# Attention sinks of the first key tiles taken from the tiles themselves, and sink values in one f32r pass over stacked parts

**Profiler page.** One profiled execution on the slowest core, in us unless ns is written; L12 is line 12 of the kernel. 1 busy time (PEld: TensorE's weight loads), 2 busy tenths in 40 slices (PEclk: granted clock), 3 DMA queues, 4 the chain that ended last, 5 costly groups with the idle time before them and its releaser, 6 DMA issues.

```text
span 1385.8 us, 21528 instructions
## 1 busy us (share of the span) xinstructions
PE 1358.2 (98%) x7415; PEld 1208.2 (87%) x7416; DVE 702.8 (51%) x1310; ACT 450.7 (33%) x871; POOL 423.1 (31%) x595
## 2 busy tenths in 40 slices
PE   8999989999999999999999999999999999999997
PEld 7999678888887899988889999888899999888896
DVE  8886572242645544544444554544444554444453
ACT  6887441241433431322222231312222232212221
POOL 3111021112403550514334160514324160523431
PEclk9999999999999999999999999999999999999999
DMA  6450362130301111110111011110111111110111
GB/s 125 102 113 32 131 224 95 45 121 31 122 0 31 31 31 46 47 31 31 30 30 30 30 30 45 45 30 30 30 30 30 33 33 43 42 31 30 30 45 45
DMA packets 96879, 73.34 MB, mean 53 GB/s; under 512 B 45472, under 2 KB 78272, under 8 KB 96832
## 3 DMA queue, kind: packets, MB, share of 16 engines
q1 hardware_dynamic: 92560, 62.20, 14.9%
q0 software_dynamic: 3904, 10.52, 2.2%
q10 hardware_dynamic: 368, 0.02, 0.0%
HBM read 62.48 MB, written 10.23 MB: 52 GB/s over the span
## 4 chain that ended last, share of the span: by engine, by line
PE 70%; DVE 1%; POOL 1%; issue 0%; ACT 0%; POOLq 0%; DVEq 0%; ACTq 0%
PE ps L2141 37%; PE ps L2116 32%; PE ps L2061 0%; POOL w_lo L738 0%; PE ps L2047 0%; DVE h_lo L1577 0%; ACT w_hi L977 0%; DVE mix L1552 0%; DVE t_u L1589 0%; POOLq L58 0%; PE ps L2070 0%; DVE t_c L1603 0%; POOL out_dram L807 0%; DVE t_u L1608 0%; DVE row_sum L1541 0%
## 5 line engine op out<-in xcount | busy, mean ns | idle before, releaser
L2116 PE MATMUL ps<-x_hi,w_hi 128*128 128x384 f32 x896 | 301.2, 336 | 2.9 <-DVE t_u L1589 1.6
L1619 DVE SCALAR_TENSOR_TENSOR acc<-ps,mix,acc 128x512 f32<-128x512 f32 x180 | 135.0, 751 | 329.3 <-PE ps L2141 329.2
L2141 PE MATMUL ps<-w_hi,h_hi 128*128 128x512 f32 x768 | 300.2, 391 | 0.0
L2116 PE MATMUL ps<-x_hi,w_lo 128*128 128x384 f32 x896 | 299.9, 335 | 0.0
L2116 PE MATMUL ps<-x_lo,w_hi 128*128 128x384 f32 x896 | 299.8, 335 | 0.0
L2141 PE MATMUL ps<-w_hi,h_lo 128*128 128x512 f32 x768 | 299.7, 390 | 0.0
L2141 PE MATMUL ps<-w_lo,h_hi 128*128 128x512 f32 x768 | 299.6, 390 | 0.0
L738 POOL TENSOR_TENSOR w_lo<-w_raw,w_hi 128x256 fp32r<-128x256 f32 x224 | 157.3, 739 | 87.2 <-ACT w_hi L977 87.2
L2116 PEld LDWEIGHTS ps<-x_hi,w_hi 128*128 128x128 f32 x896 | 168.2, 188 | 6.1 <-DVE t_u L1589 2.5
L2141 PEld LDWEIGHTS ps<-w_hi,h_hi 128*128 128x128 f32 x768 | 144.2, 188 | 33.1 <-DVE h_lo L1577 5.3
L2141 PEld LDWEIGHTS ps<-w_hi,h_lo 128*128 128x128 f32 x768 | 144.2, 188 | 30.5
(11 more groups left out here) (306 smaller groups left out, 1742.5 us busy)
## 6 DMA issues: line engine op xcount, KB each, us to landing
w_raw<-in_moe_w_dram SPq DMA_DIRECT2D x64, 256.0 KB, 2.9
w_raw<-in_moe_w_dram SPq DMA_DIRECT2D x16, 1024.0 KB
first_raw<-in_moe_w_dram SPq DMA_DIRECT2D x4, 1024.0 KB, 8.4
stage_a<-in_moe_w_dram SPq DMA_DIRECT2D x4, 1024.0 KB, 5.4
stage_b<-in_moe_w_dram SPq DMA_DIRECT2D x4, 1024.0 KB, 7.4
y_rows_dram<-y_blk POOLq DMA_DIRECT2D x14, 256.0 KB
q_raw<-in_q_dram SPq DMA_DIRECT2D x12, 256.0 KB, 3.3
k_raw<-in_k_dram SPq DMA_DIRECT2D x12, 256.0 KB, 4.2
```

Of the source, the lines that this page charges most:

```text
L1619: dve.scalar_tensor_tensor(out=acc[:, m, :], in0=ps[:, 4 + t % 3, :], scalar=mix_flat[:, bass.ds(e + m * (E + 1), 1)], in1=acc[:, m, :], o ...
L2116: last = pe.matmul(ps[:, bank, 0:CT], w_part[:, j, w, ks], x_part[:, x, k, cols], start=(opens and k == 0 and h == 0), stop=(k == 1 and h ...
L2141: last = pe.matmul(ps[:, 4 + t % 3, :], h_part[j][:, a, t // 3, ts], w_part[:, 2 * j + a, :], start=(j == 0 and a == 0 and n == 0), stop=( ...
```

**Timings so far.**

| what | value |
|---|---|
| median of three runs | 1387.85 us (1385.99 to 1389.59) |
| span of the profiled execution | 1385.8 us |
| TensorE busy | 1358.2 us, 98% |
| VectorE / ScalarE / GpSimd busy | 702.8 / 450.7 / 423.1 us |
| chain that ended last, TensorE | 70%, of it L2141 37% and L2116 32% |
| L2141, 512 columns, f32r | 3 x 768 matmuls |
| granted TensorE clock, 0 to 160 us | 1.00 |
| 120 to 140 us: PE / DVE / ACT busy | 19.28 / 11.12 / 12.03 us |
| 0 to 20 us: PE / DVE / ACT busy | 17.10 / 15.26 / 10.33 us |

**Task.**

```python
B, H, S, D = 2, 8, 768, 64            # n_sink = 4, window = 128
scores = (1.0 / np.sqrt(D)) * np.matmul(q, k.transpose(0, 1, 3, 2))
pos = np.arange(S)
is_sink = pos[None, :] < int(n_sink)
rel = pos[:, None] - pos[None, :]
keep = is_sink | ((rel >= 0) & (rel < int(window)))
scores = np.where(keep, scores, -1000000000.0)
a = np.exp(scores - np.max(scores, axis=-1, keepdims=True))
a = a / (np.sum(a, axis=-1, keepdims=True) + 1e-09)
x = np.matmul(a, v)                   # then: layer 1 (one expert a row), layer 2 (all 8 experts)
```

**Modification.** For j = 0 only the tile's own keys are multiplied, masked, transposed and multiplied with values; for j = 0 and 1 the sinks are kept by the mask inside the key tiles, and the four separate sink columns are dropped. For j = 2 to 5 (16 of 24 steps) the sink probabilities are stored three times by GpSimd (rounded, rounded, remainder), transposed together into 96 rows, and multiplied in one f32r matmul with stacked sink values (rounded, remainder, rounded) in place of an f32 matmul. The stacked values are made once by two more DMAs and two VectorE instructions. The values are read from `v_all`; `v_use` and its copies are gone.

```diff
+        def with_sinks(s):
+            return s >= 0 and (s // 2) % JT >= 2
+        def columns(s):
+            j = (s // 2) % JT
+            return PART if j == 0 else WIN if j == 1 else CW
+        def key_tiles(s):
+            return 1 if (s // 2) % JT == 0 else 2
...
+            for n in range(1, 3):
+                pool.dma_start(v_sink[32 * n:32 * n + HH * SINKS, :, :, :], v_sink[0:HH * SINKS, :, :, :]) \
+                    .then_inc(sink_values_copied, 16)
...
-                    pool.tensor_tensor(v_use[:, t, :], v_all_flat[:, bass.ds(lin(i, 2 * DM, t * DM), DM)], ones_row,
-                                       ALU.mult).then_inc(v_ready, 1)
...
+                    pool.tensor_tensor(third(0), p_sink, ones_sink, ALU.mult).then_inc(sink_highs, 1)
+                    pool.tensor_tensor(third(1), p_sink, ones_sink, ALU.mult)
+                    pool.wait_ge(sink_highs, sinks_to(s))
+                    pool.tensor_tensor(third(2), p_sink, third(0), ALU.subtract).then_inc(sinks_packed, 1)
...
-                    last = act.activation(pr[:, c % 2, l, :], sc[:, c % 2, l, :], ACT.Exp,
+                    last = act.activation(pr[:, c % 2, l, 0:n], sc[:, c % 2, l, 0:n], ACT.Exp,
...
+            def split_sink_values():
+                flat = [x.rearrange("p b u n -> p (b u n)") for x in (v_stack[:, :, :, :], v_sink[:, :, :, :])]
+                dve.wait_ge(sink_values_copied, 32)
+                dve.tensor_copy(flat[0][0:96, :], flat[1][0:96, :]).then_inc(sink_values_rounded, 1)
+                dve.wait_ge(sink_values_rounded, 1)
+                dve.tensor_tensor(flat[0][32:32 + HH * SINKS, :], flat[1][32:32 + HH * SINKS, :],
+                                  flat[0][32:32 + HH * SINKS, :], ALU.subtract).then_inc(sink_values_split, 1)
...
-                            pe.matmul(ps[:, 2 * par + h, a * WIN:(a + 1) * WIN], q_part[rows, par, a, :],
-                                      k_part[rows, 2 * half + a, :, :].rearrange("p t n -> p (t n)"),
+                            last = pe.matmul(ps[:, 2 * par + h, a * WIN:a * WIN + keys * PART], q_part[rows, par, a, :],
+                                             k_part[rows, 2 * half + a, 0:keys, :].rearrange("p t n -> p (t n)"),
...
-                    for t in range(2):
-                        pe.transpose(ps[:, 4 + l // 2, ((l % 2) * 2 + t) * PART:((l % 2) * 2 + t + 1) * PART],
+                    for t in range(key_tiles(s)):
+                        last = pe.transpose(ps[:, 4 + l // 2, ((l % 2) * 2 + t) * PART:((l % 2) * 2 + t + 1) * PART],
...
-                pe.matmul(ps[:, 7, 0:HH * D], sinkT[:, par, :], v_sink[:, (2 * i + tile) // JT, half, :],
-                          start=True, stop=False, skip_group_check=True)
+                if sinks:
+                    pe.matmul(ps[:, 7, 0:HH * D], sinkT[0:96, par, :], v_stack[0:96, m // JT, half, :],
+                              start=True, stop=False, skip_group_check=True)
```

More of the change, by code:

```diff
@@ L168, in attention_moe_moe @@
         v_all = take("v_all", [PART, TILES, DM])
-        v_use = take("v_use", [PART, 2, DM])
         qT = take("qT", [PART, 2, 2, PART])
@@ L178, in attention_moe_moe @@
         pT = take("pT", [PART, 2, HH * 2 * PART])
-        sinkp = take("sinkp", [PART, 2, HH * SINKS])
-        sinkT = take("sinkT", [PART, 2, PART])
+        sinkp = take("sinkp", [PART, 2, 3, 2 * HH * SINKS], f32r)
+        sinkT = take("sinkT", [PART, 2, PART], f32r)
         negmax = take("negmax", [PART, 2, HH])
@@ L189, in attention_moe_moe @@
         v_sink = take("v_sink", [PART, B, 2, HH * D])
+        v_stack = take("v_stack", [PART, B, 2, HH * D], f32r)
         rel = take("rel", [PART, 2, WIN])
@@ L290, in attention_moe_moe @@
         sinks_packed = sem("sinks_packed")
+        sink_highs = sem("sink_highs")
+        sinkp_zeroed = sem("sinkp_zeroed")
+        sink_values_copied = sem("sink_values_copied")
+        sink_values_rounded = sem("sink_values_rounded")
+        sink_values_split = sem("sink_values_split")
         p_transposed = sem("p_transposed")
@@ L299, in attention_moe_moe @@
         sinks_zeroed = sem("sinks_zeroed")
-        v_ready = sem("v_ready")
         before_filled = sem("before_filled")
@@ L441, in tile_of, with sinks_to @@
             return (u % 2) * (TILES // 2) + t
+        def with_sinks(s):
+            return s >= 0 and (s // 2) % JT >= 2
+        def sinks_to(s):
+            return sum(with_sinks(x) for x in range(s + 1))
+        def columns(s):
[3 more added lines that the diff above has]
+            return 1 if (s // 2) % JT == 0 else 2
         def head_of(half, l):
@@ L609, in _ @@
             pool.iota(sink_iota[:, :, :], [[0, HH], [1, SINKS]], base=0, channel_multiplier=0, **imprecise)
-            pool.memset(v_use[:, 1, :], 0.0)
             pool.memset(ones[:, :], 1.0).then_inc(consts_ready, 1)
@@ L642, in _ @@
                         .then_inc(sink_values_loaded, 16)
+            pool.wait_ge(sink_values_loaded, 16 * B * HH)
+            for n in range(1, 3):
+                pool.dma_start(v_sink[32 * n:32 * n + HH * SINKS, :, :, :], v_sink[0:HH * SINKS, :, :, :]) \
+                    .then_inc(sink_values_copied, 16)
             for c in range(2):
                 pool.dma_start(y_rows_dram[N + c:N + c + 1, :], zero[0:1, :]).then_inc(y_buffer_free[c], 16)
[L646 to L658, removed]
-                for t in range(2):
[L660 to L664, removed]
-                    pool.tensor_tensor(v_use[:, t, :], v_all_flat[:, bass.ds(lin(i, 2 * DM, t * DM), DM)], ones_row,
-                                       ALU.mult).then_inc(v_ready, 1)
-                    pack(lin(i, 4, 2 * t + 2), 1)
@@ L670, in _, with third @@
[L670 to L673, removed]
+            pool.wait_ge(sinkp_zeroed, 1)
+            for s in range(STEPS):
+                if with_sinks(s):
+                    pool.wait_ge(exp_done, s + 1)
+                    p_sink = pr[:, s % 2, :, WIN:CW]
+                    ones_sink = ones[:, 0:HH * SINKS].rearrange("p (l s) -> p l s", l=HH)
+                    def third(n):
+                        return sinkp[:, s % 2, n, 0:HH * SINKS].rearrange("p (l s) -> p l s", l=HH)
+                    if s >= 2 and with_sinks(s - 2):
+                        pool.wait_ge(p_transposed, s - 1)
+                    pool.tensor_tensor(third(0), p_sink, ones_sink, ALU.mult).then_inc(sink_highs, 1)
+                    pool.tensor_tensor(third(1), p_sink, ones_sink, ALU.mult)
+                    pool.wait_ge(sink_highs, sinks_to(s))
+                    pool.tensor_tensor(third(2), p_sink, third(0), ALU.subtract).then_inc(sinks_packed, 1)
@@ L842, in exps @@
                     act.wait_ge(p_transposed, lin(i, 4, c - 1))
+                n = columns(4 * i + c)
                 for l in range(HH):
-                    last = act.activation(pr[:, c % 2, l, :], sc[:, c % 2, l, :], ACT.Exp,
+                    last = act.activation(pr[:, c % 2, l, 0:n], sc[:, c % 2, l, 0:n], ACT.Exp,
                                           bias=negmax[:, c % 2, l:l + 1], scale=SCALE,
@@ L850, in p_evacuate @@
                 act.wait_ge(p_transposed, lin(i, 4, c + 1))
-                act.activation(pT[:, c % 2, :], banks(4, 2), ACT.Copy).then_inc(pT_ready, 1)
+                n = key_tiles(4 * i + c) * PART
+                act.activation(pT[:, c % 2, :].rearrange("p (l n) -> p l n", l=HH)[:, :, 0:n],
+                               banks(4, 2).rearrange("p (l n) -> p l n", l=HH)[:, :, 0:n], ACT.Copy).then_inc(pT_ready, 1)
             for c in range(4):
@@ L1120, in _ @@
             dve.memset(k_sink[:, :, :, :], 0.0).then_inc(sinks_begun, 1)
-            dve.memset(sinkT[:, :, :], 0.0)
+            dve.memset(sinkp[:, :, :, :].bitcast(f32), 0.0).then_inc(sinkp_zeroed, 1)
             dve.memset(ks_hi[:, :, 1, :].bitcast(f32), 0.0)
@@ L1153, in cap_near_sinks @@
                 link(dve.scalar_tensor_tensor(out=okj[:, par, :], in0=keyi[:, par, :], scalar=scal[:, 4 + par:5 + par],
-                                              in1=okay[:, par, :], op0=ALU.is_ge, op1=ALU.mult))
+                                              in1=okay[:, par, :], op0=ALU.is_lt, op1=ALU.max))
                 link(dve.tensor_scalar(cap[:, par, :], okj[:, par, :], KEEP - MASKED, MASKED, ALU.mult, ALU.add))
@@ L1159, in _ @@
             qk_lo(0, 0)
[L1161 to L1167, removed]
             qk_lo(0, 1)
@@ L1177, in mask_max @@
                 par = c % 2
[L1178 to L1183, removed]
+                if with_sinks(4 * i + c):
+                    dve.tensor_tensor(sc[:, par, :, WIN:CW], ps[:, 6, 0:4 * SINKS].rearrange("p (l s) -> p l s", l=HH),
+                                      sinkcap[:, :, :], ALU.min).then_inc(sinks_masked, 1)
+                j, n = (2 * i + c // 2) % JT, key_tiles(4 * i + c) * PART
+                caps = cap[:, j if j < 2 else 2 + j % 2, 0:n]
+                dve.tensor_tensor(sc[:, par, :, 0:n],
```

(90 more changed lines are left out.)

**Forecast.** TensorE was taken to bound steady attention steps, ScalarE the second batch's first tiles, with VectorE work counted in the first batch's fill. Savings of 5.6 + 4.4 + 2.5 = 12.5 us gave 1375.4 us, range 1370.5 to 1380.5.

**After the run.** New time over old: 0.9914, so faster.

| | before | after |
|---|---|---|
| median | 1387.68 us of four runs (1385.99 to 1389.59) | 1375.33 us of four runs (1371.67 to 1377.53) |
| ratio | | 0.9914, 95% interval 0.9901 to 0.9927 |
| profiled execution: time, span | span 1385.8 us | 1373.39 us, span 1371.8 us |
| TensorE busy | 1358.2 us | 1342.6 us |
| VectorE / ScalarE / GpSimd busy | 702.8 / 450.7 / 423.1 us | 697.7 / 446.3 / 413.9 us |

The forecast was 1375.4 us. The two traces say that the attention ends 13.4 us earlier (139.59 - 126.18), and the routing behind it keeps that distance (163.47 - 150.07 = 13.4). The spans differ by 14.0 us (1385.8 - 1371.8), so 0.6 us lie behind the attention. The last products of the attention's probabilities with the values start at 139.59 us before, so the attention takes some 10 us more of the span than the 130 us named above.

What follows compares the result with a forecast made beforehand.

Steps and rivals of the forecast that it cites:

- TensorE sets the pace of a steady step, so a cheaper sink product pays in full: Attention steps j = 2 to 5: TensorE falls from 5.13 to 4.78 us, above ScalarE's 4.4; 16 steps save 5.6 us.
- In the second batch's first tiles ScalarE takes over: Second batch, j = 0 and 1: ScalarE rules once TensorE's work shrinks; 1.5 and 0.7 us saved a step, 4.4 in all.
- The fill of the first batch gives 2.5 us net: First batch, pipeline filling: halved VectorE masks and maxima and a vanished wait, less added sink-value splitting, save 2.5 us net.
- the wait that falls away: First batch's fill: the wait for the masked sink scores disappears; counted within the 2.5 us net, with no separate size.
- the split of the sink values: First batch's fill: splitting the sink values adds about 2 us of VectorE, counted against the saving.
- A lower clock as the way to the other side: Attention: TensorE's idle gaps lower the granted clock; time 1389 us; chances 0.09 within 0.3%, 0.03 slower.
- GpSimd's longer chain: Sink steps, alternative to the clock drop: GpSimd's chain stands in each by 0.9 us; 16 give back 14 us, 1389 us.

**Why the prediction came out right, and where its terms did not.**

The measured outcome is 12.35 us (1387.68 to 1375.33), 0.86%, and its cause is less work in the attention for the engine that sets the pace of each stretch: the attention ends 13.4 us earlier by the traces, and what follows keeps that distance. Some 8 us of it come where TensorE had set the pace, 4.5 from sixteen cheaper sink products and 3.6 from the second batch's four shortened steps; 4.9 come in the fill of the pipeline, where VectorE rules; and 1.0 at the end, where a freed copy of GpSimd had stood in the way (the first scores started 0.6 us later, which goes off again). The forecast said 12.5 us. The total is right to 0.1 us, and that is luck twice over. Three of its terms are off, with errors of both signs. And the median of 1375.33 is a time that no execution had: two took 1371.7 and 1373.4 us, two 1377.3 and 1377.5 at a lower mean clock. The two traced executions, both at a mean clock of 0.996, differ by 14.0 us in their spans (1385.8 and 1371.8). That is what the change is worth at equal clock, 1.5 us more than forecast.

**TensorE sets the pace of a steady step, so a cheaper sink product pays in full.** Right, with the product sized too cheap. The step went from 5.13 to 4.84 us with TensorE still busy all of it. With the product alone put back to f32 the step was 5.12 us, the attention behind the fill 4.1 us longer for 15 products and, at equal clock, the kernel 4.6 us slower. The saving for each product was forecast as 0.35 us and is 0.28: the forecast halved the time of a 512-column product to 0.11 us for the new one, which takes 0.23 from start to start where the old one took 0.46; its transpose gave another 0.08, and the small sink scores became 0.04 us longer. 16 products give 4.5 us where 5.6 were forecast.

**In the second batch's first tiles ScalarE takes over, at 4.4 us (j = 1) and 3.6 us (j = 0) a step, which saves 4.4 us.** Mis-sized, and the engine named was the wrong one. The stretch saves 4.69 us, of which four sink products are 1.1, so the first tiles give 3.6 us. The steps in it last 4.52, 4.52, 3.51 and 4.18 us. In the 4.52 us steps ScalarE stands idle 0.66 us for TensorE's transposes of q and k, and TensorE waits 0.20 us for VectorE's divided rows (`x_rows`) in one and 0.31 us for ScalarE's copy of the transposed keys in the other. These are a loop through one PSUM bank, bank 7, which holds first the products with the values and then the transposed q and k. Its lap can be read in the changed kernel's timelines; TensorE's sink product and value products, VectorE's division, TensorE's transpose, ScalarE's copies out, and the next lap:

```profile
66.74 0.39 PE L1819 MATMUL ps<-v_stack,sinkT 96*128 96x256 f32 x1
66.97 1.90 PE L1826 MATMUL ps<-v_all,pT 128*128 128x64 f32 x16
```

```profile
68.90 0.17 DVE L1212 TENSOR_SCALAR rden<-psums 128x4 f32<-128x4 f32 x1
69.32 0.42 DVE L1217 TENSOR_TENSOR x_rows<-ps,rden 128x256 f32<-128x256 f32 x1
```

```profile
70.55 0.38 ACT L840 ACTIVATE qT<-ps 128x256 f32<-128x256 f32 x1 [0.66 <-PE ps L1733]
70.83 0.38 ACT L842 ACTIVATE kT<-ps 128x256 f32<-128x256 f32 x1
```

From 66.74 to the next sink product at 71.26 the lap is 4.52 us, and nothing that was removed in these two steps lies on it, since their own, shorter products with values come later, in the 3.51 and 4.18 us steps. In the 4.18 us step VectorE works without a pause (its operations follow each other from 78.87 to 85.58 us), so there it is VectorE that holds TensorE up. With the missing tile multiplied again the stretch was 1.6 us longer, with separate sinks in its two j = 1 steps 1.7 us. The loop itself rests on the traces; no run moved the products to another bank.

**The fill of the first batch gives 2.5 us net.** This is the step that failed most. From the first scores to the ninth the kernel saves 5.2 us, of which one sink product is 0.3: 4.9 us, twice the forecast. VectorE is the engine that rules there: it is busy 19.38 of the 20 us from 20 to 40 us, and was 17.06 before. From the first scores to the ninth its busy time (the third of the busy times below) fell by 2.5 us and its idle time by 2.7, which together are the 5.2 us (the stretch before, then after):

```profile
10.54:49.24 38.70, 35.94 (x333) 33.03 (x333) 33.80 (x77) 30.88 (x96) 6.99 (x17) 1.00 0.54 109
```

```profile
11.10:44.58 33.48, 29.96 (x282) 26.95 (x281) 31.31 (x71) 28.78 (x96) 4.17 (x13) 1.00 0.65 128
```

The forecast counted the halved masks and maxima (1.22 to 0.68 us, four of them, 2.2 us), the wait that falls away and the split of the sink values (0.68 + 1.21 = 1.9 us, as forecast). It left out that one operation of the mask preparation (`okj`) falls from 1.26 to 0.48 us, where a copy of GpSimd had run beside it (0.8 us; behind this paragraph stand the copy and the operation before, then the operation after), and that the sinks' small operations are gone from four steps (about 0.28 us from start to start each, 1.1 us): 2.2 + 0.8 + 1.1 - 1.9 = 2.2 of the 2.5 us less of busy time. The other 2.7 us are idle time of VectorE that closed up, more than the one wait of 2.0 us from which the forecast took its share. With the missing tile multiplied again the fill was 3.3 us longer, some of it by a lower clock, and with the j = 1 steps' separate sinks alone 1.5 us longer, of which 1.0 is a wait for the sink keys.

```profile
18.60 1.22 POOL L665 TENSOR_TENSOR v_use<-v_all,ones 128x512 f32<-128x512 f32 x1
```

```profile
18.84 1.26 DVE L1153 SCALAR_TENSOR_TENSOR okj<-keyi,scal,okay 128x256 f32<-128x256 f32 x1
```

```profile
16.92 0.48 DVE L1169 SCALAR_TENSOR_TENSOR okj<-keyi,scal,okay 128x256 f32<-128x256 f32 x1
```

**What was not in the sum.** The tail gave 1.0 us: the last packing of the sinks no longer waits behind a copy. The start of the first scores was 0.56 us later in this trace. Adding up, 4.5 + 3.6 + 4.9 + 1.0 - 0.6 = 13.4 us, the attention's measured gain. These are parts of a timeline and not prices of its causes: the parts put back one by one (the f32 product 4.1 us for 15 of 16, the missing tile 4.9, the j = 1 sinks 3.2, the copies 4.1 with some 1.1 of it by the clock) come to more than 13.4 us even without the j = 0 sinks, which no run put back alone. And totals are a coarser measure than the stretches: what lies behind the last value products took 1246.2 us before and 1245.6 after, but 1244.3 to 1249.9 in the variants, which don't touch it.

**A lower clock as the way to the other side.** It was named, with GpSimd's longer chain, at 14 us. GpSimd's chain of three stores stayed hidden: TensorE's steady steps show no wait for it. The clock is real and smaller. The changed kernel's four runs were 1371.7, 1373.4, 1377.3 and 1377.5 us, with mean granted clocks of 0.997, 0.996, 0.991 and 0.991. With idle time of 0.6 and 1.7 us on TensorE in the fill, the profile of the kernel with the f32 product, which is the same up to that point, shows half clock for 17 us, and that execution was 5.7 us slower than the other three of its kernel (1383.7 against 1378.0). With dummy transposes in those gaps four runs lay within 1372.5 to 1374.1 us. So 1.7 us of the 14.0 are missing in the median, and some 4 to 5 us in an execution with the lower clock; that it is this drop in the fill is likely but not shown, since the drop was not seen in a profile of the changed kernel, only in its variants. The kernel before spreads with its clock too, over 1385.7 us (0.997) to 1390.9 us (0.993) in nine runs, so a drop alone is not new with the change. The Trainium skill, "TensorE: Matmul & The Clock Gate", Part 1, says that the moment at which the clock first rises under steady matmuls varies from run to run. The drops in these runs vary likewise: two kernels with the same work up to that point, one at 1.00 and one at 0.50.

**The freed copies of GpSimd.** The forecast gave them no price. Put back in the kernel with the dummy transposes, with the same one-column operation ahead of each as the kernel before had, they left the steady steps at 4.84 us but made the attention 4.1 us longer: 1.7 in the fill, 1.1 by a drop of the clock that the copies aren't shown to cause, 1.1 in the tail. The trace before shows them at two places: 0.8 us in the mask preparation, and in the tail, where TensorE waited 0.7 us for a packing behind a copy. So part of what the shorter steps give could be collected only because the copies went too. How much of the 13.4 us they would explain alone, in the kernel before, was not measured.

**What to carry to other kernels.**

Price a removed operation by the engine that rules its own stretch: here 0.28 us a step came from TensorE in steady steps, while in the fill it came from VectorE's removed operations and closed gaps. When the ruling engine gets faster by more than the next engine's slack, look for the loop through shared buffers (here one PSUM bank, 4.52 us a lap) before taking the next engine's busy time as the new floor. Work that is taken from TensorE leaves gaps; where they come in a fill, compare the granted clock of several executions, and try dummies that don't hold up the next real work (here the fill took 33.47 us with them and 33.48 without).

**What the runs showed of the hardware.**

A copy by GpSimd of 128 x 512 elements, both inputs in SBUF, holds up some VectorE operations that start just after it until the copy ends: the addition on the denominators (`rden`, 4 elements) took 1.01 us in place of 0.16, and a mask operation with two SBUF inputs 1.26 in place of 0.48. Others kept their time beside a copy: with the copies put back behind a one-column operation (one copy ran from 51.29 to 52.33 us), the reciprocal at 51.40 took 0.18 us and the division from PSUM at 51.61 took 0.42. It goes the other way too: a GpSimd store of 16 elements took 1.29 us where 0.22 is usual, beside VectorE's split of the sink values. The Trainium skill, "SBUF — State Buffer", "Who interferes with whom", says that the two share one pair of ports as an exclusive lock and that the one that comes second blocks fully; the traces agree, 0.85 us for the late operation.

```profile
32.09 1.29 POOL L696 TENSOR_TENSOR sinkp<-pr,ones 128x16 fp32r<-128x16 f32 x1
33.34 0.21 POOL L698 TENSOR_TENSOR sinkp<-pr,sinkp 128x16 fp32r<-128x16 f32 x1
```

Those are two rows of GpSimd's timeline in the kernel with the copies put back behind a one-column operation; VectorE's split ran from 32.08 to 33.30 us. And the products of q and k with 128 columns start every 0.11 us as a pair, those with 256 columns every 0.12 us: halving the columns of these short products saved almost nothing (12 of them take 0.82 us with the next gap in place of 0.91).
